# Retention and two mixtures on one core: the loads of k and v issued by GpSimd, k three chunks and v two chunks ahead

### What is the reference?

```python
def _attn_ref(q, k, v):               # each 4 x 8 x 768 x 64, fp32
    gamma = 1.0 - 2.0 ** (-5.0 - np.arange(H))
    for t in range(S):
        state = gamma * state + einsum('bhd,bhe->bhde', k[:, :, t], v[:, :, t])
        y[:, :, t] = scale * einsum('bhd,bhde->bhe', q[:, :, t], state)

def reference(...):
    x = attention output as (3072 tokens, 512)
    x = _moe_ref(x, phi, w1, w2)                    # 8 experts, 32 slots in all
    return _moe2_ref(x, expert_emb, tau, w1b, w2b)  # 8 experts, one for each token
```

### What was edited?

`load_k` and `load_v` move from SyncE's program to GpSimd's, with the same waits, buffers and sizes. GpSimd issues the loads of k for chunks 0 and 1 and of v for chunk 0 ahead of the loads of phi and tau, those of k for chunk 2 and v for chunk 1 ahead of its first multiply, and then in chunk n the load of v for chunk n + 2 ahead of the multiply, and that of k for chunk n + 5 behind it. SyncE keeps the loads of q and of the weights, and its wait for `y_ready`, which paces the quarters of w1.

```diff
@@ SyncE
             load_two_q(0)
-            load_k(0)
             sp.dma_start(cst[:, EARLY:CONSTS], consts[:, EARLY:CONSTS]).then_inc(all_consts_in, 16)
+            load_two_q(1)
             for n in range(NT):
-                if n + 1 < NT:
-                    load_k(n + 1)
-                if n == 0:
-                    load_two_q(1)
-                elif n % 2 and n + 3 < NT:
+                if n % 2 and n + 3 < NT:
                     load_two_q((n + 3) // 2)
-                load_v(n)
+                sp.wait_ge(y_ready, n + 1)
                 for m in range(max(n - 2, 0) * 3 // 2, max(n - 1, 0) * 3 // 2):
@@ GpSimd
             pool.sem_inc(ks_ready, 3)
+            def load_k(n):
+                pool.wait_ge(ks_ready, n + 1)
+                pool.dma_start(k_raw[n % 3].rearrange("p (h d) -> p h d", h=H),
+                               k[n // CH, :, n % CH * P:(n % CH + 1) * P, :].rearrange("h p d -> p h d")
+                               ).then_inc(k_in[n % 3], 16)
+
+            def load_v(n):
+                pool.wait_ge(y_ready, n + 1)
+                pool.dma_start(v_raw[n % 3].rearrange("p (h d) -> p h d", h=H),
+                               v[n // CH, :, n % CH * P:(n % CH + 1) * P, :].rearrange("h p d -> p h d")
+                               ).then_inc(v_in[n % 3], 16)
+
+            load_k(0)
+            load_k(1)
+            load_v(0)
...
-            scale_k(0)
-            scale_k(1)
+            load_k(2)
+            load_v(1)
+            for n in range(2):
+                scale_k(n)
+                load_k(n + 3)
             for n in range(NT - 2):
                 c = n % CH
+                load_v(n + 2)
                 if c < CH - 1:
                     pool.wait_ge(update_ready, n - n // CH + 1)
                 pool.wait_ge(scores_ready, n + 1)
                 scale_k(n + 2)
+                if n + 5 < NT:
+                    load_k(n + 5)
```

More of the change, by code:

```diff
@@ L287, in load_w2 @@
                              src[e].rearrange("(k p) d -> p k d", p=P)).then_inc(w_in[slot], 16)
[L289 to L297, removed]
             def load_two_q(m):
@@ L735, in _ @@
             pool.wait_ge(gate_out, 16)
-            for v in range(WT):
-                load_gates(0, v)
+            for w in range(WT):
+                load_gates(0, w)
             for i in range(2, 4):
```

### What does the profiler show before the change?

How to read it: one execution, slowest core, us unless ns; L and a number is a source line. 1 busy time by engine, 2 the same in 40 slices (tenths; PEclk the granted TensorE clock), 3 DMA queues, 4 the chain that set the end, 5 groups by cost and what they waited for, 6 DMA issues and landing times.

```text
span 366.7 us, 8946 instructions
## 1 busy us (share of the span) xinstructions
PE 334.3 (91%) x3536; PEld 250.6 (68%) x3537; DVE 140.7 (38%) x257; ACT 136.4 (37%) x243; POOL 105.7 (29%) x111
## 2 busy tenths in 40 slices
PE   7699999999999997999853999999999999999990
PEld 4588778787877874333141377888888888888870
DVE  2475565554455534604039982220222022201200
ACT  6255445455444533012011655442344224432310
POOL 4221121122112210001120365543644364533221
PEclk9899999999999999899965899999999999999996
DMA  8999999999999999899667501211211121111010
GB/s 210 243 289 263 286 293 297 297 273 257 279 289 287 269 342 377 289 389 386 226 174 266 206 22 57 72 59 45 72 44 57 43 72 43 57 46 59 30 63 31
DMA packets 81966, 67.46 MB, mean 184 GB/s; under 512 B 52648, under 2 KB 65144, under 8 KB 81920
## 3 DMA queue, kind: packets, MB, share of 16 engines
q1 hardware_dynamic: 77808, 57.27, 53.3%
q0 software_dynamic: 4096, 9.53, 7.8%
q10 hardware_dynamic: 16, 0.02, 0.0%
HBM read 58.93 MB, written 7.88 MB: 182 GB/s over the span
## 4 chain that ended last, share of the span: by engine, by line
PE 69%; DMA 10%; DVE 7%; SPq 7%; POOL 2%; issue 2%; ACT 0%; POOLq 0%; DVEq 0%
PE ps L1457 33%; PE psAB L1215 5%; PE psAB L1241 5%; PE psAB L1304 4%; DMA W<-in_k_dram 4%; DMA W<-in_moe_w_dram 3%; PE psAB L1448 3%; PE ps L1233 3%; PE ps L1147 3%; PE psAB L1248 2%; PE ps L1159 2%; SPq L308 2%; DMA W<-in_q_dram 2%; PE ps L1172 2%; SPq L352 2%
## 5 line engine op out<-in xcount | busy, mean ns | idle before, releaser
L1035 DVE SCALAR_TENSOR_TENSOR h_low<-psAB,h_high 128x1024 fp32r<-128x1024 f32 x24 | 28.3, 1220 | 98.5 <-ACT h_high L571 98.5
L660 POOL TENSOR_TENSOR W<-W,cst 128x512 f32<-128x512 f32 x24 | 25.7, 1071 | 100.2 <-DMA W<-in_k_dram 65.7
L583 ACT ACTIVATE yout<-ps,gates 128x512 f32<-128x512 f32 x24 | 16.5, 689 | 88.1 <-PE ps L1457 86.8
L1457 PE MATMUL ps<-w_high,h_high 128*128 x176 | 44.7, 396 | 0.0
L1457 PE MATMUL ps<-w_low,h_high 128*128 x176 | 43.6, 390 | 0.0
L1457 PE MATMUL ps<-w_high,h_low 128*128 x176 | 43.5, 389 | 0.0
L694 POOL DMA_INDIRECT out_dram<-yout,target x24 | 24.2, 1010 | 62.5 <-ACT yout L583 61.8
L815 DVE TENSOR_TENSOR W<-psAB,cst 128x1024 f32<-128x1024 f32 x24 | 29.4, 1224 | 25.5 <-PE psAB L1215 25.5
L1457 PEld LDWEIGHTS ps<-w_low,h_high 128*128 128x128 f32 x176 | 33.0, 188 | 7.1
L1457 PEld LDWEIGHTS ps<-w_high,h_low 128*128 128x128 f32 x176 | 33.0, 188 | 6.9
L1457 PEld LDWEIGHTS ps<-w_high,h_high 128*128 128x128 f32 x176 | 32.2, 188 | 6.6 <-issue 0.3
(11 more groups left out here) (238 smaller groups left out, 457.6 us busy)
## 6 DMA issues: line engine op xcount, KB each, us to landing
W<-in_moe_w_dram SPq DMA_DIRECT2D x36, 512.0 KB, 6.7
W<-in_moe_w_dram SPq DMA_DIRECT2D x7, 2048.0 KB, 10.4
W<-in_q_dram SPq DMA_DIRECT2D x12, 512.0 KB, 6.2
W<-in_k_dram SPq DMA_DIRECT2D x24, 256.0 KB, 5.7
W<-in_v_dram SPq DMA_DIRECT2D x24, 256.0 KB, 7.0
W<-in_moe_w_dram SPq DMA_DIRECT2D x2, 1024.0 KB, 6.1
w_raw<-in_moe_w_dram SPq DMA_DIRECT2D x4, 512.0 KB, 9.1
token_rows<-rows POOLq DMA_DIRECT2D x4, 384.0 KB, 4.7
```

The costliest lines, as they stand in the source:

```text
L660: nc.gpsimd.tensor_tensor(ks[n % 2].rearrange("p (h d) -> p h d", h=H), k_raw[n % 3].rearrange("p (h d) -> p h d", h=H), fac, ALU.mult).th ...
L1035: V.scalar_tensor_tensor(h_low[u][:, part_of], psAB[:, part_of], 0.0, h_high[u][:, part_of].bitcast(fp32), ALU.max, ALU.subtract).then_inc ...
L1457: return mm(z, of_tile(h, v)[:, j, :], w[:, ds(at + j * DM, DM)], **flags)
```

### What were the times without the change?

| what | before |
|---|---|
| time, median of 3 runs | 368.03 us (367.32 to 368.49) |
| span of the profiled execution | 366.7 us |
| TensorE matmul busy | 334.3 us, 91% |
| VectorE, ScalarE, GpSimd busy | 140.7, 136.4, 105.7 us |
| moved by DMA | 67.46 MB, mean 184 GB/s |
| packets under 512 B | 52,648 of 81,966 |
| loads of k and of v | 24 each, 256 KB, median 5.7 and 7.0 us from issue to landing |

### What did the forecast say?

TensorE was taken to pace retention, with DMA engines lacking slack, and weights to bound the stage behind. From 368.0 us, 1.8 (k) + 2 (q) = 3.8 us off and 1.8 us given back made 366.0 us, range 361.5 to 371.5 us.

### What happened to the run time?

Slower: a run takes 1.3% more time than it did.

The changed kernel takes 373.42 us (median of 4 runs, 371.91 to 374.50), the kernel before 368.26 us beside it: ratio 1.0128, 95% interval 1.0085 to 1.0171. It is about 5 us slower. The profiled executions differ by 5.8 us (372.5 against 366.7 us).

What follows compares the result with a forecast made beforehand.

Steps and rivals of the forecast that it cites:

- the second load of q: Start of the kernel: landing 8.10 us after issue, it releases VectorE at 12.33 us; standing further ahead, it gains 2 us.
- The late loads of k: Retention, 92 to 130 us: late k costs about 1.2 and 0.6 us; asking about one chunk sooner can return 1.8 us.
- GpSimd's issues: Retention: two issues of some 0.9 us plus the 1.07 us multiply, about 2.9 us of a 5.3 us chunk, fit.
- a first multiply at 9.5 us: Start: GpSimd's issues ahead move its first multiply from 7.0 to about 9.5 us, still before 12.33 us.
- The give-back by the weights: Stage behind retention, bound by weights: they lose bandwidth to earlier k and v, giving back 1.8 us of 3.8 us.
- The rival: GpSimd's issues take 2 us or more, delaying the first multiply and k: about 373 us; slower overall had chance 0.26.

### Why was the prediction wrong?

Two steps failed: the second load of q, put down as a gain of 2 us, was a loss of 1.7 us, and TensorE's supply of instructions, the largest term, was not in the sum.

**The cause of the slowdown.** The changed kernel takes 373.4 us against 368.3 us mainly because TensorE runs out of instructions; the later start is the second part. In two traces of it TensorE stops 4 and 2 times for 4.7 and 3.8 us in all, inside loops that hold no wait, and the chunks with a stop are 7.3 and 4.4 us longer. The first of the two traces adds up: the first chunk's scores are masked 1.7 us later, the chunks with a stop take 7.3 us more, those that had waited for k 1.9 us less, the first interval 0.5 us less and all that follows retention 0.7 us less, 5.9 us together against 5.8 us between the two profiled executions. The longest stop, 2.5 us, is followed by matmuls at the 1.2 GHz level, so that its chunk takes 9.2 instead of 4.9 us. Over the seven profiled executions that had such stops (all with k or v issued by GpSimd) there were 17 of 0.4 us or more. All stand at places a multiple of 256 TensorE records apart (within one record), and each ended 1.28 to 1.62 us after the end of the 16 KB instruction load whose turn it was by that count. They need both things at once, loads issued by GpSimd and full DMA engines. The same kernel with w1 moved out of retention (DMA share 0.61 from 60 to 80 us) had none; with w1 started at 50 us it had none before 71 us and five after; with k and v in SyncE's queue and w1 in place, four kernels out of four had none. With k alone or v alone on GpSimd's queue the stops were 2.14 and 1.26 us. With k and v issued as early but from ScalarE's hardware queue there was none, so the longer lead alone does not bring them; that kernel is weaker evidence, because TensorE waited for ScalarE in it.

**Why the loads come late is only partly shown.** k and v travel in 4,096-byte packets of 272 ns median when GpSimd issues them, in 256-byte packets of 18 ns from SyncE. The Trainium skill, DMA: Bandwidth & Descriptors, section "Queues, rings and completion order", says that each DMA engine takes turns between queues by whole packets. If a record of the trace is such a packet, which no run here shows, a turn of the software queue lasts some 15 times longer (272 against 18 ns), and the two medians fit. It does not explain by itself a delay of microseconds, and no run changed the packet size alone; this stays open. The Trainium skill, Runtime: NRT & Kernel Launch, section "Instruction fetch mechanics", says that engines load instructions in 16 KiB blocks and that the cost of crossing from one to the next is "mostly hidden". The 16,384-byte packets agree; hidden the crossing was not in the 17 stops.

**The late loads of k, expected to return 1.8 us.** Right: the two chunks that had waited for k became 1.9 us shorter. The loads went out sooner than was said (about one chunk): 24.1 us ahead of their chunk's mask of the scores in the median instead of 13.9 us, which is two chunks.

**The second q load, expected 2 us sooner because it is issued sooner.** Wrong in sign. It released VectorE at 13.84 us, 1.5 us later than the 12.33 us before, and the first mask of the scores (VectorE's first operation on a chunk's scores) came 1.7 us later. It was issued at 2.58 instead of 4.13 us, but loads of k and v in another queue, three of them (768 KB) by 4.3 us and not only the first of k, shared the DMA engines with it. Two kernels show that such loads delay it. With only v issued by GpSimd and SyncE's order otherwise as before, it was issued at 4.31 and landed at 13.97 us, against 4.13 and 12.23 us. With five loads of k and v issued by 6.04 us instead of three by 4.3 us, it released VectorE at 15.04 us. What stands ahead of it in its own queue weighs as well: ahead of the large constants (450.5 KB) it landed at 8.95 us with two loads of k on GpSimd's queue, and released VectorE at 9.04 us with nothing of k and v there.

**GpSimd's issues, estimated at 0.9 us and harmless.** Right in steady state: 0.928 and 0.897 us measured, and with w1 out of the way the intervals between chunks agree within 0.01 us from the third on, with GpSimd busy 10.88 or 4.17 us of 20. At the start the estimate of a first multiply at 9.5 us was right (9.09 us) but not its harmlessness: in one of two traces the chain of the changed kernel runs through those issues, and the first scores, at half clock, end at 14.55 us.

**The give-back by the weights, 1.8 us.** Wrong: what follows the last mask took 229.8 us before and 229.1 us after, and between 228.4 and 231.7 us in the kernels whose w1 stayed inside retention. The load of w2 that ends that chain took 11.69 and 11.68 us. It starts 5.2 us later than before, since its buffer comes free only when TensorE has done the first layer of an earlier expert; so it follows retention.

**The rival, 373 us by slow issues of GpSimd.** Its time was right by luck and its mechanism wrong: the issues took 0.9, not 2 us. Every term of the sum was a wait that the profile names; the term that decided, TensorE's supply of instructions (4.7 and 3.8 us of stops), was in neither the sum nor the rivals.

### What carries over to other kernels?

When DMA engines are full, moving loads to another queue is no free reordering: bytes asked for sooner on one queue delay what another queue has first in line, and the loads that suffer may be the instructions of the busiest engine. Look for idle time that is put down to "issue" inside a group of equal instructions, and for an instruction packet that ends just before the engine goes on. Count the engine's records up to each stop: if the counts differ by multiples of one number, the engine waits for its next block of instructions. Judge by several traces, since the places are fixed but at which of them the engine stops changes from one execution to the next, and try moving the competing traffic away: if the stops vanish, it is contention and not the issuing engine.

### What was not expected of the hardware?

- TensorE can stand still for up to 3.33 us between two matmuls of one loop. It went on 1.28 to 1.62 us after the end of a 16 KB instruction load in 17 of 17 cases, at places 256 records or a multiple of it apart.
- Behind stops of 1.81, 1.87, 2.50 and 3.33 us TensorE's granted clock fell from full (2.4 GHz) to 0.50 (1.2 GHz); behind one of 2.08 and two of 1.73 us it stayed at full.
- Issued by GpSimd, loads with rows of 256 bytes are moved as 4,096-byte packets (packets under 512 bytes fell from 52,648 to 3,496), yet the time for a byte hardly changes: 272 ns for 4,096 bytes against 16 times 18 = 288 ns.
- An issue of a transfer from ScalarE took up to 4.79 us while the DMA engines were full; GpSimd's issues of the same loads stayed at 0.9 us (at most 1.15 us in any kernel here).
- VectorE's 128x512 multiply of q took 1,145 ns on average instead of 914 ns in the changed kernel, because more of them ran beside GpSimd's multiply of k: alone one takes 680 to 700 ns, beside it about 1,300 ns, and that was so for 18 of 24 instead of 9. The average was 1,145 ns too in the changed kernel with w1 moved away, whose chunks lost nothing by it.
